# The score tile of two heads: block-diagonal q and one stacked k in place of five column runs

### What is the reference?

```python
scores = scale * np.matmul(q, k.transpose(0, 1, 3, 2))
thresh = np.max(scores, axis=-1, keepdims=True) - tau
scores = np.where(scores >= thresh, scores, -1000000000.0)
attn = np.exp(scores - np.max(scores, axis=-1, keepdims=True))
attn = attn / (np.sum(attn, axis=-1, keepdims=True) + 1e-09)
out = np.matmul(attn, v)
...
g = xn @ w_gate          # first layer on the normed rows of out, then a second layer
return (g / (1 + exp(-g)) * (xn @ w_val)) @ w_out
```

### Which lines change?

The tile `TL` gets tensors of its own. `q_mix` holds the 64 last queries of the first head on partitions 0 to 63 in columns 0 to 63, those of the second head on partitions 64 to 127 in columns 64 to 127, and zeros elsewhere, once rounded and once as remainder. `k_mix` holds the first head's keys on the lower 64 partitions and the second head's on the upper 64. Each half of the keys is then three products (rounded with rounded, rounded with remainder, remainder with rounded). Both tensors have one buffer and are filled by DMA from `k_stack` and `q_split`: seven copies before the first step, five in each step for the pair that follows. TensorE waits for them at the tile, and ScalarE waits for them before it writes `q_split` anew. The gap tensors only place others in memory.

```diff
--- before.py
+++ after.py
@@ -46,6 +46,7 @@
 BLOCKS = TILES * FULL + FULL + 1
 SLOTS = 3
 STACKS = 16 * 4
+MIX_0, MIX = 16 * 7, 16 * 5
 
 
 DM, FF = 512, 1536
@@ -134,10 +135,12 @@
             first_x = sb("first_x", [P, KT, CT], F32, early)
             sb("first_gap", [P, 7 * 2 * 2 * P - KT * CT], F32, early)
             first_work = sb("first_work", [P, KT, CT], F32, early)
+            k_mix = sb("k_mix", [P, 2, S], F32R, early)
 
         last_slot = sb("w_ring2", [P, 7, 2, 2 * P], F32R)
         wo_hi = sb("wo_hi", [P, 2, 2, DM], F32R)
         wo_lo = sb("wo_lo", [P, 2, 2, DM], F32R)
+        sb("wo_gap", [P, KT * CT * 2 + 512 + 2 * S - 14 * 2 * P - 8 * DM], F32)
         w_ring = [sb(f"w_ring{i}", [P, 7, 2, 2 * P], F32R) for i in range(RING - 1)] + [last_slot]
         w_raw = sb("w_raw", [P, 2, KT, 2 * P], F32)
         w_sum = sb("w_sum", [P, 4, 2, P], F32)
@@ -177,6 +180,8 @@
             row_sum_eps = sb("row_sum_eps", [P, 2 * TILES], F32, att)
             row_inv = sb("row_inv", [P, 2 * TILES], F32, att)
 
+            q_mix = sb("q_mix", [P, 2, P], F32R, att)
+
 
         xs = sb("xs", [P, 7, 2, 2, HT], F32R)
 
@@ -237,6 +242,7 @@
         s_q_scaled = sem("s_q_scaled")
         s_q_lo = sem("s_q_lo")
         s_stack = [sem(f"s_stack{i}") for i in range(2)]
+        s_mix = sem("s_mix")
         s_k_hi = sem("s_k_hi")
         s_k_lo = sem("s_k_lo")
         s_hi0 = sem("s_hi0")
@@ -427,6 +433,32 @@
                     sp.dma_start(q[rows, S + LEFT:2 * S + LEFT],
                                  src[D:P, part, :]).then_inc(s_stack[par], 16)
 
+            def mix_q_0():
+
+
+                q = q_stack[0][:, :].bitcast(F32)
+                for a in range(2):
+                    rows, cols = slice(a * D, a * D + D), slice(a * LEFT, a * LEFT + LEFT)
+                    left = slice(FULL * P, S) if a == 0 else slice(S + LEFT, S + 2 * LEFT)
+                    for part in range(2):
+                        sp.dma_start(q_mix[rows, part, cols].bitcast(F32),
+                                     q[part * D:part * D + D, left]).then_inc(s_mix, 16)
+
+            def mix_k(par):
+
+                k, to = k_stack[par][:, :, :, :].bitcast(F32), k_mix[:, :, :].bitcast(F32)
+                sp.dma_start(to[0:D, :, :], k[0:D, 0, :, :]).then_inc(s_mix, 16)
+                sp.dma_start(to[D:P, :, 0:FULL * P], k[D:P, 1, :, LEFT:S]).then_inc(s_mix, 16)
+                sp.dma_start(to[D:P, :, FULL * P:S], k[D:P, 1, :, 0:LEFT]).then_inc(s_mix, 16)
+
+            def mix_q():
+
+                src = q_split[:, :, :].bitcast(F32)
+                for a in range(2):
+                    rows, cols = slice(a * D, a * D + D), slice(a * LEFT, a * LEFT + LEFT)
+                    left = slice(FULL * P, S) if a == 0 else slice(0, LEFT)
+                    sp.dma_start(q_mix[rows, :, cols].bitcast(F32), src[rows, :, left]).then_inc(s_mix, 16)
+
             def load_v(p, par):
                 with nc.allow_non_contiguous_dma("rows of 256 bytes"):
                     for a in range(2):
@@ -536,6 +568,14 @@
                         sp.wait_ge(s_split0, 2)
                         sp.wait_ge(s_k_lo0, 1)
                     load_k(s + 2, k_raw)
+                if has(at, -1):
+                    if not has(at, -2):
+                        sp.wait_ge(s_k_lo, s + 1)
+                    sp.wait_ge(s_scores, s * TILES + TL + 1)
+                    hold(sp)
+                    mix_k(1 - par)
+                    with nc.allow_non_contiguous_dma("rows of 256 bytes"):
+                        mix_q()
                 if at == 1:
                     load_part(0)
                     load_part(1)
@@ -585,6 +625,12 @@
                         sp.wait_ge(s_x1[par], 48 * (pairs // 2) + 1)
                 load_x(K + 1)
 
+            sp.wait_ge(s_hi0, 6)
+            sp.wait_ge(s_split0, 2)
+            sp.wait_ge(s_k_lo0, 1)
+            mix_k(0)
+            with nc.allow_non_contiguous_dma("rows of 256 bytes"):
+                mix_q_0()
             attention_steps(sp, step)
             load_next_part(2)
             load_out_rows(1)
@@ -628,22 +674,19 @@
                     pe.wait_ge(s_k_lo, s)
 
                 if t == TL:
-
-                    parts = [[(FULL * P, 0, 0, 0, HALF), (S, 1, LEFT, 0, HALF)],
-                             [(FULL * P, 0, HALF, 0, HALF), (S, 1, LEFT + HALF, 0, HALF - LEFT),
-                              (S, 1, 0, HALF - LEFT, LEFT)]]
+                    pe.wait_ge(s_mix, s * MIX + MIX_0)
+
+                    for c in range(2):
+                        for n, (q_part, k_part) in enumerate(((0, 0), (0, 1), (1, 0))):
+                            mm = pe.matmul(psum[:, 2 * (t % SLOTS) + c, 0:HALF], q_mix[:, q_part, :],
+                                           k_mix[:, k_part, c * HALF:(c + 1) * HALF], start=(n == 0), stop=(n == 2))
                 else:
                     col, head = (t * P, 0) if t < TL else (S + 2 * LEFT + (t - TL - 1) * P, 1)
-                    parts = [[(col, head, c * HALF, 0, HALF)] for c in range(2)]
-                for c in range(2):
-                    for n, (col, head, key, to, count) in enumerate(parts[c]):
-                        dst = psum[:, 2 * (t % SLOTS) + c, to:to + count]
+                    for c in range(2):
                         for part in range(2):
-                            mm = pe.matmul(dst, q_stack[par][:, col:col + P],
-                                           k_stack[par][:, head, part, key:key + count],
-                                           start=(n == 0 and part == 0),
-                                           stop=(part == 1),
-                                           skip_group_check=(n > 0))
+                            mm = pe.matmul(psum[:, 2 * (t % SLOTS) + c, 0:HALF], q_stack[par][:, col:col + P],
+                                           k_stack[par][:, head, part, c * HALF:(c + 1) * HALF],
+                                           start=(part == 0), stop=(part == 1))
                 mm.then_inc(s_scores, 1)
 
             def transposes(s, par, g, at):
@@ -888,6 +931,8 @@
 
                 if n == 0:
                     act.wait_ge(s_q_raw, s * 16 + 16)
+                    if at != 0:
+                        act.wait_ge(s_mix, s * MIX + MIX_0)
                     act.activation(q_split[:, 0, :], q_raw[:, :], ACT.Identity,
                                    scale=q_scale[:, 0:1]).then_inc(s_q_hi, 1)
                 else:
@@ -1179,7 +1224,7 @@
         def _(dve):
             dve.sem_inc(s_mask, SLOTS)
             for par in range(2):
-                dve.memset(q_stack[par][:, S:S + LEFT].bitcast(F32), 0.0).then_inc(s_setup_v, 1)
+                dve.memset(q_mix[:, par, :].bitcast(F32), 0.0).then_inc(s_setup_v, 1)
             dve.memset(ones[:, :], 1.0).then_inc(s_setup_v, 1)
             dve.wait_ge(s_const, 16)
 
```

### Where does the old version spend its time?

One profiled execution on the slowest core, in us unless ns is written; L12 is line 12 of the kernel. 1 busy time (PEld: TensorE's weight loads), 2 busy tenths in 40 slices (PEclk: granted clock), 3 DMA queues, 4 the chain that ended last, 5 costly groups with the idle time before them and its releaser, 6 DMA issues.

```text
span 1162.5 us, 18645 instructions
## 1 busy us (share of the span) xinstructions
PE 1120.5 (96%) x6572; PEld 986.9 (85%) x6572; DVE 763.8 (66%) x1572; ACT 550.8 (47%) x1024; POOL 316.3 (27%) x382
## 2 busy tenths in 40 slices
PE   4899999998999999999999999999999999999998
PEld 4777777766679989999999999989999999999997
DVE  6888888879777686455664455776857445554543
ACT  5788888776654443422243223544434222442222
POOL 4888887868533220001000000223200000000000
PEclk8999999999999999999999999999999999999999
DMA  6545547452386566944547542686575654555441
GB/s 132 139 121 127 122 106 192 109 116 52 102 325 238 183 253 246 353 163 161 207 183 297 178 176 85 240 328 238 206 289 216 246 196 175 209 187 221 163 146 54
DMA packets 80348, 217.40 MB, mean 187 GB/s; under 512 B 28560, under 2 KB 42896, under 8 KB 71056
## 3 DMA queue, kind: packets, MB, share of 16 engines
q1 hardware_dynamic: 77600, 215.80, 54.3%
q10 hardware_dynamic: 2672, 0.60, 0.3%
HBM read 149.33 MB, written 58.21 MB: 179 GB/s over the span
## 4 chain that ended last, share of the span: by engine, by line
PE 83%; DVE 7%; issue 4%; POOL 2%; ACT 2%; DMA 0%; SPq 0%; DVEq 0%; POOLq 0%; ACTq 0%
PE psum L746 14%; PE psum L748 14%; PE psum L747 14%; PE psum L642 6%; PE psum L671 6%; PE psum L807 4%; PE psum L808 4%; PE psum L805 4%; PE psum L695 4%; PE psum L791 4%; PE psum L792 4%; PE psum L793 4%; DVE probs L1229 2%; DVE h_raw L1310 1%; DVE neg_max L1214 1%
## 5 line engine op out<-in xcount | busy, mean ns | idle before, releaser
L746 PE MATMUL psum<-xs,w_ring 128*128 128x384 f32 x1008 | 341.5, 339 | 6.2 <-DVE two_sum L1310 2.8
L748 PE MATMUL psum<-xs,w_ring 128*128 128x384 f32 x1008 | 338.8, 336 | 0.0
L747 PE MATMUL psum<-xs,w_ring 128*128 128x384 f32 x1008 | 338.4, 336 | 0.0
L746 PEld LDWEIGHTS psum<-xs,w_ring 128*128 128x128 f32 x1008 | 189.2, 188 | 18.8 <-DVE h_raw L1310 5.2
L747 PEld LDWEIGHTS psum<-xs,w_ring 128*128 128x128 f32 x1008 | 189.4, 188 | 5.2
L748 PEld LDWEIGHTS psum<-xs,w_ring 128*128 128x128 f32 x1008 | 189.5, 188 | 0.0
L1066 ACT ACTIVATE h_hi<-h_raw 128x384 fp32r<-128x384 f32 x144 | 75.8, 527 | 215.7 <-DVE h_raw L1341 131.4
L642 PE MATMUL psum<-k_stack,q_stack 128*128 128x288 f32 (+2 forms) x672 | 120.6, 320 | 19.9 <-DVE probs L1229 10.8
L1214 DVE TENSOR_REDUCE neg_max<-psum 128x1 f32<-128x576 f32 x144 | 108.4, 753 | 28.4 <-PE psum L642 26.8
L1229 DVE SCALAR_TENSOR_TENSOR probs<-psum,thresh,probs 128x576 f32<-128x576 f32 x144 | 117.1, 813 | 14.3 <-ACT probs L916 13.1
L926 ACT ACTIVATE probs_t<-psum 128x512 f32<-128x512 f32 (+1 forms) x176 | 100.2, 570 | 52.2 <-PE psum L671 50.9
(11 more groups left out here) (99 smaller groups left out, 1757.3 us busy)
## 6 DMA issues: line engine op xcount, KB each, us to landing
w_ring<-w_parts SPq DMA_DIRECT2D x48, 1792.0 KB, 7.5
w_parts<-w_ring SPq DMA_DIRECT2D x24, 1792.0 KB, 8.3
wo_raw<-wo SPq DMA_DIRECT2D x36, 512.0 KB, 8.7
q_stack<-q_split SPq DMA_DIRECT2D x60, 144.0 KB, 2.5
k_raw<-kT SPq DMA_DIRECT2D x28, 288.0 KB, 4.7
w_raw<-wg SPq DMA_DIRECT2D x12, 512.0 KB, 4.4
w_raw<-wv SPq DMA_DIRECT2D x12, 512.0 KB, 4.4
y<-stage SPq DMA_DIRECT2D x3, 1536.0 KB, 6.3
```

Source lines behind the costliest of these rows:

```text
L746: pe.matmul(dst, w_hi, x_hi, start=(fresh and k == 0), stop=False, skip_group_check=True)
L747: pe.matmul(dst, w_hi, x_lo, start=False, stop=False, skip_group_check=True)
L748: mm = pe.matmul(dst, w_lo, x_hi, start=False, stop=(k == 1), skip_group_check=True)
```

### How fast was the old version?

| what | before |
|---|---|
| median of three runs | 1168.47 us (1164.14 to 1168.92) |
| profiled execution, its own time | 1164.37 us, span 1162.5 us |
| PE (matmul) busy | 1120.5 us, 96% of the span |
| DVE, ACT, POOL busy | 763.8 us (66%), 550.8 us (47%), 316.3 us (27%) |
| all score products (L642) | 672 matmuls, 120.6 us busy |
| last score product starts | 295.0 us |

### What was expected?

The prediction took TensorE to set the attention stage's pace (busy 28.89 of 29.00 us). About 8 us over eleven pairs, net of the saving, and 3 to 5 us at the start gave about 11 us more: 1179 us, range 1165 to 1192.

### What happened to the run time?

Run time went up by 2.8%.

The kernel takes 1196.51 us (median of four runs, 1193.76 to 1196.85), beside a median of 1168.7 us for the kernel before. As a ratio that is 1.0277 (95% interval 1.0246 to 1.0308); these two medians alone give 1.0238, and the times of the kernel before scatter between 1159.8 and 1169.6 us over the case. So the change costs 28 to 32 us. The prediction was slower, at 1179 us, and the time lies 4.5 us above its range.

A forecast was written before the change was run, and what follows sets the result against it.

The forecast's parts named there:

- The main cause: Attention steps: ScalarE may write q_split only after the k_mix and q_mix copies land, 2 to 3.5 us late, holding TensorE.
- the net price of that wait in a steady pair: Steady attention pairs: 0.3 to 1.3 us a pair net, 4 to 14 us over eleven pairs, 8 as the middle.
- the credit for the shorter products: Mixed tile on TensorE: 576 of 2304 columns fewer, 0.35 us saved a pair, at most 0.56 by count.
- The lateness and the halving: ScalarE's q_split write: copies land 2 to 3.5 us late; a longer period gives them time, so about half is paid.
- The start: First pair's mixed tile: seven copies must land first, so it runs near 20 to 21 us, 3 to 5 us more.
- The saving: Mixed tile's products: 0.35 us a pair, 4 to 6 us over the eleven or so steady pairs.

### Why was the prediction right in direction and too small?

**The main cause** was named beforehand: after the change ScalarE may write q_split for the next pair only when the DMA copies into q_mix have read it, and those copies are issued last, behind k's remainder, two large loads and three k_mix copies. Their lateness stops ScalarE, the transposes' PSUM bank isn't emptied, and TensorE stands. With the q_mix copies put ahead of the loads, and ScalarE waiting for these two alone, the kernel took 1168.92 us instead of 1196.51, 1.0042 times the kernel before instead of 1.0277: 27.6 us of the 28 to 32 go with that wait.

**What failed was the net price of that wait in a steady pair, and in it the credit for the shorter products.** The prediction put the copies 2 to 3.5 us late, let half of that be paid, because a longer step gives the copies more time, credited 0.35 us of products saved, and came to 0.3 to 1.3 us a pair, 8 us as the middle over eleven pairs. Its own terms give a little more: half of 2 to 3.5 less 0.35 is 0.65 to 1.4 us, 7 to 15 us over eleven pairs. Measured: 18.92 us a steady step against 17.15, so 1.8 us more, and 19.6 us over the eleven steps. The lateness and the halving alone, 1 to 1.75 us, were about right, at their upper end: a step with 2.7 to 3.6 us of wait is followed by one with 0.2 to 0.6 us, 1.8 us in the mean of six. The credit was not paid out: with the ten old products put back, and the copies and waits kept, the time moved by no more than the measurement is uncertain (1.0264 beside 1.0277).

The trace shows why. From one write of q_split the work goes round through GpSimd's remainder of k, the loads and copies in SyncE's queue and the landing of the q_mix copies, which releases the next write: 19.40 and 18.13 us in two steps in a row, with ScalarE waiting for that landing in every one of the steps 3 to 9. A step can't be shorter than this round, and the mixed tile's products aren't on it. The prediction had the pieces of it: from the write at 130.90 us to the landing that it estimated at 150 to 151.5 us are 19.1 to 20.6 us, where a step took 17.15. What it gained back came on the round itself: k's remainder was done 9.7 us after the write in the mean of six steps, and 11.0 us after it in the kernel before.

TensorE's side of the wait was dearer than its length: in the step shown, 2.67 us of ScalarE's wait became 2.08 us of TensorE's, but after it TensorE worked some 3 us at half the clock (granted 0.50), and its eight score products took 2.27 us instead of 1.30. No run takes the clock apart from the stall, so what it adds to a step isn't shown.

**Not foreseen: one step at 10 us.** The prediction priced eleven steady pairs and the start, and took nothing for a step in which the copies land far later than usual. In the thirteenth step they took up to 10.8 us to land, and the step lost 10.1 us against the kernel before. A store of 768 single values is under way at that time; with 24-byte pieces in place of the 4-byte ones ScalarE's wait there fell from 10.3 to 3.0 us, that step from 28.61 to 21.35 us, and the kernel from 1.0277 to 1.0218. A new wait makes the worst landing of the whole kernel count, not the median one.

**The start was right where it arises.** The prediction had the first pair's tile run at 20 to 21 us, 3 to 5 us later, for the seven copies ahead of it; it ran at 21.08 us, after a wait of 6.5 us. The next write of q_split came 6.1 us late, and 3.9 us late where the q_mix copies had been moved forward. But with them moved forward, making the first pair by the old products gained nothing in the measured time (1.0043 against 1.0042), so the start must not simply be added to the sum.

In the two profiles the parts add up: 6.1 us at the start, 19.6 in the eleven steps and 10.1 in the thirteenth, less 3.9 us regained behind it, make the 32 us by which the feed-forward layers start later. The prediction had 11.

**The saving exists and is smaller than the 0.35 us predicted.** With the waits out of the way a steady step takes 16.9 us against 17.15, about 0.25 us less for the 576 columns saved. Over eleven steps that is under 3 us, and the kernels with the q_mix copies moved forward still end 0.4% behind the kernel before. The trace of the kernel with the copies moved shows where part of this is lost: it is 2.2 us behind at step 10 and 5.0 us at the first feed-forward product; most of the difference falls between the writes of steps 13 and 14, where ScalarE waits 5.4 us for k_raw and in the kernel before 2.8 us. The store of single values is issued shortly before that wait in both (235.72 and 233.46 us); whether it makes the wait, no run tests. With the copies made only once the remainder is 0.14% with an interval that includes zero. How the rest divides between the start and the added traffic in those late steps was not taken apart.

### What carries over to other kernels?

When DMA copies are added that read a single-buffered tensor, ask when its producer writes it next, and count back through the queue: the small copies took 3.8 us in the median to land behind the large loads here, and 1.9 us ahead of them. Add up the round from one write of the producer to the next, copies included. If it is longer than the step, as here with 18.9 us beside 17.15, it is the step, and work saved off the round gains nothing. Place the copy whose source is wanted first right behind its producer, let the producer wait for that copy alone, and look for the step in which the copy lands latest. If the saving is 0.25 us in a step of 17, any new wait must be shown to be free.

### What did the runs show of the hardware that was not expected?

- A TensorE stall of 2.08 us after work at full clock was followed by about 3 us at a granted clock of 0.50 (1.2 GHz of 2.4), with eight score products at 2.27 us instead of 1.30.
- One store of 3 KB in 4-byte pieces, issued by ScalarE, took 13.4 us to land and held copies of another queue up to 10.8 us; in 24-byte pieces (144 packets in its queue instead of 784) it took 6.2 us and those copies 5.0 us at most. The page "DMA: Bandwidth & Descriptors" of the Trainium skill ("Rules for kernel authors") says a strided last dimension becomes one descriptor per element, which fits the 784 packets for 768 values.
- 640 KB more of DMA copies per step cost a steady step nothing, once no engine waited for them: 16.9 us with the copies and 16.9 without.
